# Spread maximum in another PSUM bank, held lower halves, and exponentials by head on ScalarE

### Which function is being tuned?

```python
def _attn_ref(q, k, v):            # q, k, v: 8 x 8 x 576 x 64, float32
    k_p = k.reshape(B, H, Sp, pool, D).mean(axis=3)      # 576 keys pooled to 72
    v_p = v.reshape(B, H, Sp, pool, D).mean(axis=3)
    scores = scale * np.matmul(q, k_p.transpose(0, 1, 3, 2))
    scores = scores - np.max(scores, axis=-1, keepdims=True)
    attn = np.exp(scores)
    attn = attn / (np.sum(attn, axis=-1, keepdims=True) + 1e-09)
    return np.matmul(attn, v_p).astype(np.float32)

def reference(...):
    x = attention output as 4608 rows of 512
    x = _moe_ref(x, ...)      # each row goes to the best of 8 experts, 512 -> 1024 -> 512
    return _moe2_ref(x, ...)  # one feed-forward, 512 -> 2048 -> 512, x * sigmoid(x)
```

### Which lines change?

The matmul that spreads the largest value goes to `ps_m` and moves into `value_gates` (for the second batch of a round, and the first of round 0); the turned queries no longer wait for `v_top_done`, the keys do. The subtraction on VectorE goes: VectorE makes the row maximum and its scaled negative (`nmx`), and ScalarE takes the exponentials straight from PSUM with one instruction for each head (8 for a tile, 16 for the tile of both batches), the negative maximum as bias. The next scores wait for the exponentials (`exp_done`) in place of the subtraction (`sub_done`). The lower halves of x are left out in steps j = 1 and 2 of a routing round and made up at most two a step later; `xs` has four buffers for this, and the scatter waits for `x_low`.

```diff
--- before.py
+++ after.py
@@ -60,6 +60,7 @@
 HP2 = P // 2
 SPAN = TILES * P
 CHUNK = 3
+XS = 4
 RING = 5
 KV = POOL * D
 GC = D + 2 * E + 1
@@ -74,6 +75,13 @@
 FIRST = [sum(len(x) for x in HEADS[:c]) for c in range(TILES + 1)]
 GROUPS = FIRST[TILES]
 PER_ROUND = GROUPS // CHUNK
+
+
+LOWS_BY = []
+for n in range(NTL + 2):
+    busy = TILES <= n < NTL and n % TILES in (1, 2)
+    held = LOWS_BY[-1] if LOWS_BY else 0
+    LOWS_BY.append(held if busy else min(max(n - 2, 0), held + 2))
 
 
 def value_runs(side):
@@ -212,7 +220,7 @@
     kp2 = arena(1, TILES * 2 * D).rearrange("p (c u d) -> p c u d", c=TILES, u=2)
     vp = arena(1, TILES * D).rearrange("p (c d) -> p c d", c=TILES)
     vpT = arena(1, CHUNK * P)[0:D, :]
-    xs = [arena(1, DM) for u in range(2)]
+    xs = [arena(1, DM) for u in range(XS)]
     zrow = arena(1, XW)
     qrow = arena(1, DM)
     zero = qrow[:, 0:P]
@@ -229,6 +237,7 @@
     ebase = sb("ebase", [P, E])
     base = sb("base", [P, E])
     mx = sb("mx", [P, H])
+    nmx = sb("nmx", [P, H])
     sm = sb("sm", [P, H])
     rs = sb("rs", [P, H])
     lgm = sb("lgm", [P, H, 2 * E])
@@ -317,6 +326,7 @@
     x_ps = sem("x_ps")
     x_done = sem("x_done")
     x_high = sem("x_high")
+    x_low = sem("x_low")
     v_part_done = sem("v_part_done")
     v_max_done = sem("v_max_done")
     v_max_ps = sem("v_max_ps")
@@ -363,9 +373,6 @@
             engine.wait_ge(vp_first, 1)
         else:
             engine.wait_ge(vp_ready, 3 * r + j)
-
-    def scale_step(r, side):
-        return TILES * r + MIX + 1 if side else max(2, TILES * r)
 
     def parts_of(i):
 
@@ -574,6 +581,7 @@
             r, j0, _ = ROUTES[i]
             pool.wait_ge(routed, i + 1)
             for j in tiles:
+                pool.wait_ge(x_low, TILES * r + j0 + j + 1)
                 g.indirect_dma_start(out=t.x_sorted,
                                      out_offset=bass.IndirectOffsetOnAxis(ap=pos_i[:, r, j0 + j:j0 + j + 1], axis=0),
                                      in_=xrow[r % 2][:, j0 + j, :], in_offset=None).then_inc(x_out[r % 2], 16)
@@ -620,10 +628,12 @@
             keys_pooled(pe, r, j)
             if j == 0:
                 wait(pe, vg_ready, 3 * r)
+                wait(pe, v_top_done, 2 * r)
             elif j == 1:
                 pe.wait_ge(kT_ready, 3 * r + 1)
             elif r == 0:
                 pe.wait_ge(vg_ready, 2)
+                pe.wait_ge(v_top_done, 1)
             else:
                 pe.wait_ge(based, r)
             if r == 0 and j == 2:
@@ -648,6 +658,10 @@
             pe.wait_ge(vT_ready, 3 * r + j + 1)
             if r == 0 and j == 0:
                 pe.wait_ge(gates_in, 32)
+            if j == 2:
+                spread_value_max(r, 1)
+            elif r == 0 and j == 1:
+                spread_value_max(0, 0)
             for c in range(CHUNK):
                 block_c = CHUNK * j + c
                 for side in range(2):
@@ -664,7 +678,6 @@
         def queries_T(n):
             pe.wait_ge(qrow_ready, n + 1)
             wait(pe, qT_ready, n)
-            wait(pe, v_top_done, sum(scale_step(r, side) <= n - 2 for r in range(PAIRS) for side in range(2)))
             for c in range(HP):
                 mm = m.transpose(ps_q[:, c * P:(c + 1) * P], qrow[:, c * P:(c + 1) * P], t.ident[:])
             mm.then_inc(qT_ps, 1)
@@ -676,7 +689,7 @@
                 pe.wait_ge(kT_ready, 3 * r + 2)
             if j == MIX:
                 pe.wait_ge(kT_ready, 3 * r + 3)
-            wait(pe, sub_done, n)
+            wait(pe, exp_done, n)
             for side, rows in sides(j):
                 for c in range(HP):
                     for u in range(2):
@@ -732,8 +745,8 @@
         def spread_value_max(r, side):
 
             pe.wait_ge(v_max_done, 2 * r + side + 1)
-            pe.wait_ge(qT_ready, min(NTL, scale_step(r, side) + 2))
-            m.matmul(ps_q[:, 0:P], v_max[:].broadcast_to([P, P]), t.ident[:], start=True, stop=True).then_inc(v_max_ps, 1)
+            m.matmul(ps_m[:, 0:P], v_max[:].broadcast_to([P, P]), t.ident[:], start=True, stop=True,
+                     skip_group_check=True).then_inc(v_max_ps, 1)
 
         def spread_expert_max():
 
@@ -757,7 +770,6 @@
                 value_gates(0, 0)
                 values_T(0, 1)
                 value_gates(0, 1)
-                spread_value_max(0, 0)
             if n < NTL and j == 3:
                 keys_T(r, 2)
             if n < NTL and j == 4:
@@ -779,8 +791,6 @@
                 places(PAIRS - 1)
             if n < NTL and j == 0 and r >= 1:
                 spread_value_max(r, 0)
-            if n < NTL and j == 5:
-                spread_value_max(r, 1)
             if 1 <= n <= NTL:
                 probs_T(n - 1)
             if n == NTL:
@@ -829,14 +839,19 @@
             r, j = divmod(n, TILES)
             if j == 0:
                 wait(act, x_out[r % 2], 16 * TILES * (r // 2))
-            a.copy(x_halves(n)[0], xs[n % 2]).then_inc(x_high, 1)
+            a.copy(x_halves(n)[0], xs[n % XS]).then_inc(x_high, 1)
 
         def exponentials(n):
             j = n % TILES
             act.wait_ge(sub_done, n + 1)
-            at = slice(D if j > MIX else 0, S if j < MIX else 5 * P)
-            p = p_sb[n % 2][:, at]
-            a.activation(p, p, ACT.Exp, scale=1.0 / POOL / float(D) ** 0.5).then_inc(exp_done, 1)
+            wait(act, pT_ps, n - 1)
+            for side, rows in sides(j):
+                for c in range(HP):
+                    for u in range(2):
+                        at = side * D + (2 * c + u) * SP
+                        ins = a.activation(p_sb[n % 2][rows, at:at + SP], ps_s[rows, u, c * SP:(c + 1) * SP], ACT.Exp,
+                                           bias=nmx[rows, u * HP + c:u * HP + c + 1], scale=1.0 / POOL / float(D) ** 0.5)
+            ins.then_inc(exp_done, 1)
 
         def gate_exponentials(i):
             n = ROUTES[i][2]
@@ -910,18 +925,13 @@
             v.tensor_reduce(vp[:, 0:CHUNK, :], slot(c).rearrange("p c (j d) -> p c d j", j=POOL), AX.X,
                             ALU.add).then_inc(vp_first, 1)
 
-        def subtract_max(n):
-            j = n % TILES
+        def row_max(n):
             ps = ps_s[:, :, 0:HP * SP].rearrange("p u (c s) -> p u c s", c=HP)
             top_of = mx[:].rearrange("p (u c) -> p u c", u=2)
             dve.wait_ge(s_ps, n + 1)
             v.tensor_reduce(top_of, ps, AX.X, ALU.max).then_inc(mx_done, 1)
             dve.wait_ge(mx_done, n + 1)
-            wait(dve, pT_ps, n - 1)
-            for side, rows in sides(j):
-                to = p_sb[n % 2][rows, side * D:side * D + S].rearrange("p (c u s) -> p u c s", c=HP, u=2)
-                ins = v.tensor_tensor(to, ps[rows], over(top_of[rows], [rows.stop - rows.start, 2, HP, SP], 3), ALU.subtract)
-            ins.then_inc(sub_done, 1)
+            v.tensor_scalar(nmx[:], mx[:], -1.0 / POOL / float(D) ** 0.5, None, ALU.mult).then_inc(sub_done, 1)
 
         def rows_out(n):
             r, j = divmod(n, TILES)
@@ -933,7 +943,7 @@
             link(v.reciprocal(rs[:], sm[:]))
             v.tensor_tensor(lgm[:].rearrange("p (g h) e -> p g h e", g=2), ps[:, :, :, D:D + 2 * E],
                             over(parts, [P, 2, 4, 2 * E], 3), ALU.mult)
-            v.tensor_tensor(xs[n % 2].rearrange("p (g h d) -> p g h d", g=2, h=4), ps[:, :, :, 0:D],
+            v.tensor_tensor(xs[n % XS].rearrange("p (g h d) -> p g h d", g=2, h=4), ps[:, :, :, 0:D],
                             over(parts, [P, 2, 4, D], 3), ALU.mult).then_inc(x_done, 1)
             dve.wait_ge(x_done, n + 1)
             v.tensor_reduce(lg[:, j, :], lgm[:].rearrange("p h e -> p e h"), AX.X, ALU.add).then_inc(lg_done, 1)
@@ -941,7 +951,7 @@
         def low_x(n):
             high, low = x_halves(n)
             dve.wait_ge(x_high, n + 1)
-            v.tensor_tensor(low, xs[n % 2], high, ALU.subtract)
+            v.tensor_tensor(low, xs[n % XS], high, ALU.subtract).then_inc(x_low, 1)
 
         def value_part(r, j):
             values_pooled(dve, r, j)
@@ -956,7 +966,7 @@
         def value_scale(r, side):
 
             dve.wait_ge(v_max_ps, 2 * r + side + 1)
-            v.tensor_reduce(v_top[:], ps_q[:, 0:P], AX.X, ALU.max).then_inc(v_top_done, 1)
+            v.tensor_reduce(v_top[:], ps_m[:, 0:P], AX.X, ALU.max).then_inc(v_top_done, 1)
             dve.wait_ge(v_top_done, 2 * r + side + 1)
             link(v.tensor_scalar(v_bits[:], v_top[:].bitcast(I32), EXP_MASK, None, ALU.bitwise_and))
             link(v.tensor_scalar(v_bits[:], v_bits[:], 19 * ONE_EXP, None, ALU.max))
@@ -1081,10 +1091,14 @@
         pool_first_keys(0)
         pool_first_keys(1)
         pool_first_values()
+        lows = 0
         for n in range(NTL + 2):
             r, j = divmod(n, TILES)
             if n < NTL:
-                subtract_max(n)
+                row_max(n)
+            if n < NTL and j == 4:
+                value_part(r, 2)
+                value_max(r, 1)
             if n == 2:
```

(10 more changed lines are left out.)

### What did one profiled run look like?

One profiled execution on the slowest core, in us unless ns is written; L12 is line 12 of the kernel. 1 busy time (PEld: TensorE's weight loads), 2 busy tenths in 40 slices (PEclk: granted clock), 3 DMA queues, 4 the chain that ended last, 5 costly groups with the idle time before them and its releaser, 6 DMA issues.

```text
span 1521.1 us, 25659 instructions
## 1 busy us (share of the span) xinstructions
PE 1415.9 (93%) x7725; PEld 749.9 (49%) x7726; DVE 746.0 (49%) x1192; ACT 535.6 (35%) x746; POOL 234.4 (15%) x324
## 2 busy tenths in 40 slices
PE   5988975699999999999599999999999999999998
PEld 4877865344444454544244444444444444444443
DVE  4788788575777662221265433333242524343322
ACT  2555544154444442322154322323222323223222
POOL 5855722022222321111100000000000000000000
PEclk9999987799999999999899999999999999999999
DMA  9676731654555511112102020202020020201000
GB/s 290 185 233 202 226 142 74 191 154 153 155 163 152 159 48 41 48 48 43 63 28 56 28 56 28 55 28 55 0 82 0 33 50 28 55 28 28 28 0 28
DMA packets 124810, 131.72 MB, mean 87 GB/s; under 512 B 82640, under 2 KB 90832, under 8 KB 122448
## 3 DMA queue, kind: packets, MB, share of 16 engines
q1 hardware_dynamic: 117392, 110.95, 25.7%
q0 software_dynamic: 7360, 20.05, 3.6%
HBM read 79.77 MB, written 31.81 MB: 73 GB/s over the span
## 4 chain that ended last, share of the span: by engine, by line
PE 49%; DVE 1%; DMA 0%; ACT 0%; issue 0%; DVEq 0%; ACTq 0%
PE ps_hf L1603 24%; PE ps_o L1619 24%; DMA y_in<-y_rows 0%; PE ps_tf L1585 0%; PE ps_tf L1576 0%; DVE ymax L1723 0%; DVE o_sb L1775 0%; DVE act L1768 0%; DVE act_f L1753 0%; ACT sig L1662 0%; ACT act L1680 0%; DVE y L1809 0%; ACT y L1703 0%; DVEq L1865 0%; DVE ytop L1737 0%
## 5 line engine op out<-in xcount | busy, mean ns | idle before, releaser
L1603 PE MATMUL ps_hf<-yT,wi 128*128 (+1 forms) x1728 | 397.4, 380 | 0.0
L1619 PE MATMUL ps_o<-wo,act 128*128 128x512 f16 x1728 | 396.5, 379 | 0.8 <-DVE act L1768 0.8
L1753 DVE SCALAR_TENSOR_TENSOR act_f<-ps_hf,sig 128x512 f32<-128x512 f32 x144 | 99.5, 691 | 349.8 <-ACT sig L1662 349.8
L1619 PEld LDWEIGHTS ps_o<-wo,act 128*128 128x128 f16 x1728 | 168.9, 98 | 205.2 <-DVE act L1768 1.8
L1603 PEld LDWEIGHTS ps_hf<-yT,wi 128*128 128x128 f16 x1728 | 169.4, 98 | 202.7 <-issue 1.1
L1662 ACT ACTIVATE sig<-ps_hf,h_scale 128x512 f32<-128x512 f32 x144 | 99.0, 687 | 405.6 <-PE ps_hf L1603 405.6
L1312 PE MATMUL ps_he<-w,xT_e 128*128 x960 | 215.9, 382 | 13.9 <-DVE w L155 10.9
L1332 PE MATMUL ps_ye<-w,hT_e 128*128 x960 | 214.3, 380 | 1.6 <-DVE y_sb L1402 1.6
L1312 PEld LDWEIGHTS ps_he<-w,xT_e 128*128 128x128 f16 x960 | 93.8, 98 | 130.2 <-issue 22.6
L1768 DVE TENSOR_TENSOR act<-act_f,act 128x512 f16<-128x512 f32 x144 | 99.7, 692 | 106.8 <-ACT act L1680 106.8
L1332 PEld LDWEIGHTS ps_ye<-w,hT_e 128*128 128x128 f16 x960 | 92.4, 98 | 106.3 <-issue 2.8
(11 more groups left out here) (213 smaller groups left out, 1100.8 us busy)
## 6 DMA issues: line engine op xcount, KB each, us to landing
raw<-in_moe_w SPq DMA_DIRECT2D x16, 2048.0 KB, 8.6
raw<-in_k SPq DMA_DIRECT2D x12, 768.0 KB, 11.8
raw<-in_v SPq DMA_DIRECT2D x12, 768.0 KB, 14.3
y_in<-y_rows SPq DMA_DIRECT2D x9, 1024.0 KB, 5.4
out<-o_sb SPq DMA_DIRECT2D x9, 1024.0 KB, 3.9
w<-in_q SPq DMA_DIRECT2D x8, 640.0 KB, 8.1
w<-in_q SPq DMA_DIRECT2D x8, 512.0 KB, 7.9
wi_raw<-in_moe_w_in SPq DMA_DIRECT2D x4, 1024.0 KB, 12.1
```

The source lines that it names most:

```text
L1603: mm = m.matmul(ps_h[:, f % 2, :], wi16[:, wh, c, f * P:(f + 1) * P], rows.rearrange("p (h j c s) -> p h j c s", h=2, j=GT, c=KC)[:, yh, : ...
L1619: mm = m.matmul(ps_o[:, j, :], act16[ah][f % 2][:, j * P:(j + 1) * P], wo16[:, wh, f, :], start=(f == 0 and ah + wh == 0), stop=(f == FC2 ...
L1753: v.scalar_tensor_tensor(act_f[f % 2][:], ps_h[:, f % 2, :], DOWN, sig[f % 2][:], ALU.mult, ALU.mult).then_inc(act_done, 1)
```

### How fast was the old version?

| what | value |
|---|---|
| time, median of 3 runs (lowest to highest) | 1522.01 us (1518.42 to 1524.76) |
| profiled execution, its time / its span | 1522.72 us / 1521.1 us |
| busy over the span: TensorE / VectorE / ScalarE / GpSimd | 93% / 49% / 35% / 15% |
| last routing update of the attention program (`based`, line 1021) | at 260.86 us |
| 60 to 90 us: TensorE / VectorE / ScalarE busy, granted clock | 27.33 / 24.89 / 16.45 us of 30, 1.00 |
| 90 to 120 us | 24.75 / 22.88 / 15.83 us of 30, 0.89 |
| 180 to 210 us | 24.12 / 25.64 / 15.42 us of 30, 0.85 |

### What was predicted before the run?

TensorE was taken as the attention program's limit, busy 27 of 30 us where undisturbed. Of 29 us that can go, 6 to 8 us of costs and some returning waits leave about 21 us: 1501 us, range 1489 to 1515 us.

### What happened to the run time?

Change in run time: +0.39%.

The changed kernel takes 1525.88 us (median; 1519.16 to 1532.66) against 1520.31 us of the kernel before in the same comparison: ratio 1.0039, interval 1.0028 to 1.0051. It is slower by 0.4%, where 1501 us was forecast.

The account below looks back on a forecast made before the run.

Parts of the forecast that it names:

- 29 us to be won: Attention program, TensorE's waits for VectorE and slow matmuls behind them: 11 + 9 + 9 us that can go.
- 6 to 8 us to be lost: ScalarE's added exponentials and the next scores' wait for them, mixed tile included, with some freed waits coming back elsewhere.
- 8 exponentials ... about 1.3 to 2.1 us for a tile: ScalarE, each tile: 8 exponentials of 72 columns, at most 260 ns each, against one of 684 ns.
- just inside the step: Scores to last exponential, about 4.1 to 4.7 us, fits a step of about 5 us; mixed tile may cost 0.5 to 1 us.
- takes the first wait away whole: TensorE's wait for the spread maximum before the turned queries, 11.1 us from 60 to 240 us, goes entirely.
- most of the second and third waits goes too: Waits for the routing base before the keys (8.1 us) and the chosen experts (3.0 us) mostly go; 9 us.
- followed by slow matmuls: Outputs behind a long wait took 3.69 us against 1.95 us; some 6 x 1.7 = 10 us more, summed as 9.
- The strongest way to the other side: Exponentials at 0.3 us each, ScalarE loop 5.8 us, 36 steps lose 0.8 us each, near 1530 us; slower had 0.07.

### Why was the prediction wrong?

The main cause of the outcome: eight exponentials with the negative maximum as bias put 1.80 us a tile into ScalarE's in-order list (3.55 us for the mixed tile, the fifth of a round, which holds rows of both batches), where one instruction of 0.68 us stood, and TensorE has to wait for the last of them. With one exponential straight from PSUM in their place, and every other part and wait of the change kept (only the maximum as bias was left out), the kernel took 1509.4 us, against 1525.9 us of the change and 1520.3 us of the kernel before. So the eight instructions cost 16.4 us, and the rest of the change together with the dropped subtraction won 10.9 us, or 0.8%. That faster kernel does not subtract the maximum at all; one that does and is as fast was not run.

Two terms of the forecast failed. It set 29 us to be won, from waits of TensorE that would go and matmuls that would no longer be slow behind them, and 6 to 8 us to be lost. The runs show 10.9 us won and 16.4 us lost.

- **"8 exponentials ... about 1.3 to 2.1 us for a tile": right in the sum.** They took 1.80 us. The price of one was taken as 260 ns at most; each took 335 ns on average, but they overlap, and one follows another after 0.225 us (1.80 / 8). For the price of one of them the Trainium skill, page "ScalarE: Activation LUTs", section "What ACT_TABLE_LOAD costs", says that a bias given as a column of SBUF adds about 93 ns to an activation; the runs agree: 249 ns without and 341 ns with it, 72 columns, both in SBUF.

- **Scores to last exponential in 4.1 to 4.7 us, "just inside the step", and 6 to 8 us for all that is added: the step that failed on the side of the costs.** The estimate set this one path beside a step of 5 us, as if VectorE stood ready for the row maximum in each step. In the second round of the change that held in the first and the last step (j = 0 and 8): the row maximum started 0.2 to 0.4 us behind the scores, and the path took 4.1 to 4.4 us. In steps j = 1 to 5, with the routing and the mixed tile, the row maximum started 1.2 to 3.0 us behind the scores, each time right after VectorE's own list before it, and the path, from the start of the scores to the end of the last exponential, took 6.5 to 7.0 us. The maximum was late in these steps before, too (by 0.5 to 3.9 us), but there VectorE itself gave the bank back 1.6 us after it began (2.3 us for the mixed tile); in the change the last exponential ended 2.8 to 4.5 us after it began. With the late exponentials the rest of ScalarE's list moves back: the bank of the scores, the upper half of x, for which VectorE now waits 3.6 us in all (from 60 to 240 us; no such wait is listed before), and the copy that gathers the next queries. Of the 18.6 us for which TensorE waits for the exponentials, 7.0 us lie in the first round, 7.4 us before the scores of tiles j = 2 and 3 of the later rounds (routing), and 3.6 us behind their mixed tiles; with one exponential these are 1.6, 3.3 and 0 us. In steps where nothing else happens no time was lost: three in a row between the third and the fourth round took 4.41, 5.38 and 5.41 us, and 4.86, 5.27 and 5.40 us before. The price of the eight exponentials was 16.4 us, not 6 to 8.

- **ScalarE's list costs even where the bank of the scores is free early.** With the scores first copied out in 0.64 us, so that the bank was free early, and the same eight exponentials behind that, the kernel became slower still, 1538.9 us: TensorE's wait for the bank fell from 18.6 to 2.1 us, and the wait for the gathered queries, next in ScalarE's list, rose to 26.2 us. Three kernels that differ in ScalarE's part of a tile, an ordinary one with 0.65, 1.80 and 0.64 + 2.07 = 2.71 us, have ratios to the kernel before of 0.9922, 1.0039 and 1.0131: close to 1% of the time, 15 us, for each microsecond a tile. This is no general rate. Where VectorE kept the subtraction and gave the bank back, eight in place of one (1.33 us in place of 0.68) moved the ratio only from 1.0030 to 1.0051, with overlapping intervals. So how much of the 16.4 us is ScalarE's list and how much the hold on the bank stays open, and so does the share of the bias beside that of the number of instructions.

- **The spread in another bank "takes the first wait away whole", 11 us to win: wrong.** The spread in the other bank alone gave 1519.5 us, a ratio of 1.0012 with 1 inside its interval. The wait moved: the keys now wait for the bank until VectorE has read the maximum (3.2 us in that kernel), and the spread matmul, placed a step earlier, waits for VectorE's maximum (4.8 us). In the change itself 3.7 and 0.7 us of the 11.1 us came back in these two places. A wait for a result of an engine that is late is not removed by using another bank.

- **Less work for VectorE in the routing steps brings the routing base about 2.5 us earlier, and "most of the second and third waits goes too", 9 us to win: mostly wrong.** From 60 to 240 us the wait for the chosen experts went from 3.0 us to none that is listed; the wait for the routing base stayed, 8.1 to 7.4 us. The base hardly came earlier: the two routing steps, from the row maximum of j = 1 to that of j = 3, took 13.8, 13.5 and 14.2 us in the three rounds before and 13.9, 13.9 and 12.7 us in the change. With one exponential they took 12.8, 11.5 and 11.6 us. From 60 to 240 us VectorE's wait for ScalarE's gate exponentials grew from 0.5 to 3.6 us, which took up part of what it saved. The change without the held lower halves took 1527.4 us (ratio 1.0063, an interval that overlaps that of the change), so holding them back neither won nor lost much.

- **Long waits are "followed by slow matmuls", 9 to 10 us to win: the mechanism was right, the sign came out the other way.** The same 1588 matmuls took 191.5 us before, 200.2 us in the change and 185.0 us with one exponential, at mean granted clocks of 0.92, 0.91 and 0.97. Of these, 26.0, 41.0 and 11.3 us ran at a granted clock of 0.50 (1.2 GHz); with that time halved, the three sums are 178.6, 179.7 and 179.4 us, so nearly all of the difference is the clock. In the change the outputs behind one wait of 1.90 us took 3.68 us at 0.50, others in the same round 1.95 us at 1.00 (2.4 GHz). In the kernel with one exponential TensorE waited 13.3 us less than in the change (20.5 against 33.8 us) and its matmuls took 15.2 us less. The sum of TensorE's waits did not fall from the kernel before to the change, 33.1 to 33.8 us: those for VectorE went from 29.3 to 13.3 us and those for ScalarE from 3.8 to 20.5 us.

- **The gain that was missed.** Taking the subtraction off VectorE was counted only as a part of the routing steps. With the spread and the held halves kept, putting one exponential straight from PSUM in place of subtraction and exponential moved the time from 1524.5 to 1509.4 us. No other part that was run paid, and the eight instructions spent this gain. Part of it may be the subtraction itself, which that kernel leaves out.

- **The strongest way to the other side came near, by other numbers.** That rival had the loop through ScalarE lose 0.8 us in each of 36 steps, 29 us, at 0.3 us an exponential, and end near 1530 us. The exponentials followed one another after 0.225 us, they cost 16.4 us, and the loss came in the busy steps, not in all 36. That the kernel ended at 1525.9 us is in part luck for the rival, because less was won than it counted.

What stays open besides: how much of the gain with one exponential needs the spread and the held halves was not run apart.

### What carries over to other kernels?

Where engines run in-order lists and wait for each other in every tile, a step of work moved from one to another moves the waits with it: before you count a wait as won, ask what else stands behind the moved work in the list of the engine that receives it, and whether the engine whose result is awaited will itself be any earlier. Price the moved work in the steps in which it starts late, not in the steady ones. And eight small instructions in place of one are dear for their fixed part: here, in SBUF, 72 columns took 249 ns without and 341 ns with a bias, while 576 columns took 684 ns.

### What did the runs show of the hardware that was not expected?

Some of VectorE's instructions that read and write only SBUF take longer beside an addition that GpSimd makes in SBUF. The lower half of x takes 0.68 us alone and took 2.97 us beside such an addition; the scaled maximum, 8 columns, went from 0.17 to 1.82 us. Not all such instructions did: the reciprocal kept to 0.20 us and the reduction of the routing logits to 0.37 us beside these additions, and one lower half that ran beside one (at 63.37 us in the kernel with the spread alone) took 0.69 us. Reads of PSUM did not stretch: the row maximum kept to 0.75 us. The timeline of the kernel with the spread alone, 97 to 112 us:

```profile
105.58 2.97 DVE L954 TENSOR_TENSOR xrow<-w,xrow 128x512 f16<-128x512 f32 x1
...
106.17 3.23 POOL L552 TENSOR_TENSOR raw<-raw 128x768 f32<-128x768 f32 x2
```

and that of the kernel with one exponential, 88 to 125 us:

```profile
117.10 2.88 POOL L552 TENSOR_TENSOR raw<-raw 128x768 f32<-128x768 f32 x2
117.12 1.82 DVE L932 TENSOR_SCALAR nmx<-mx 128x8 f32<-128x8 f32 x1
```

The Trainium skill, page "GPSIMD Engine Reference", section "1. Specifications", says that GpSimd shares its SBUF interfaces with VectorE and that instructions with two SBUF inputs or in a 2-port mode contend; these rows agree for the lower half, which has two inputs in SBUF. For the scaled maximum, which has one, no run shows the mode it ran in.

A second surprise is that the eight exponentials with bias were quicker from PSUM (1.80 us) than in SBUF (2.07 us).
